# Attention: swapped transpose banks, the value run behind one score chunk, the second chunk between the transposes

**Trace summary.** How to read it: one execution, slowest core, us unless ns; L and a number is a source line. 1 busy time by engine, 2 the same in 40 slices (tenths; PEclk the granted TensorE clock), 3 DMA queues, 4 the chain that set the end, 5 groups by cost and what they waited for, 6 DMA issues and landing times.

```text
span 678.0 us, 14790 instructions
## 1 busy us (share of the span) xinstructions
PE 663.0 (98%) x5135; PEld 585.6 (86%) x5135; DVE 482.8 (71%) x1140; ACT 427.0 (63%) x879; POOL 92.1 (14%) x136
## 2 busy tenths in 40 slices
PE   8999999999999999899999999999999999999996
PEld 6788888888888888579999999999988988899995
DVE  5566766666666666576666676677999998887873
ACT  5777777777767777555656575666676655445542
POOL 7705041313132100220000000000000000101001
PEclk9999999999999999999999999999999999999999
DMA  8689879797978500459991752041200000001001
GB/s 185 156 241 243 242 174 252 185 259 176 265 173 236 123 2 19 156 208 381 398 395 45 277 193 90 15 155 49 91 1 1 1 0 1 31 17 47 1 0 47
DMA packets 95352, 93.84 MB, mean 138 GB/s; under 512 B 41920, under 2 KB 70976, under 8 KB 94784
## 3 DMA queue, kind: packets, MB, share of 16 engines
q1 hardware_dynamic: 91536, 84.39, 42.9%
q10 hardware_dynamic: 2320, 4.00, 1.9%
q0 software_dynamic: 1440, 4.72, 1.8%
HBM read 59.80 MB, written 16.78 MB: 113 GB/s over the span
## 4 chain that ended last, share of the span: by engine, by line
PE 88%; DVE 5%; ACT 3%; issue 1%; DMA 1%; POOL 0%; ACTq 0%; DVEq 0%
PE score_banks L1215 14%; PE turn L950 12%; PE score_banks L1245 11%; PE score_banks L935 11%; PE score_banks L1230 10%; PE score_banks L1267 8%; PE score_banks L907 5%; PE score_banks L908 5%; PE turn L1267 4%; PE score_banks L913 2%; ACT prob L1315 1%; PE turn L857 1%; PE turn L1193 1%; PE turn L1202 1%; PE score_banks L1130 1%
## 5 line engine op out<-in xcount | busy, mean ns | idle before, releaser
L1320 ACT ACTIVATE probT<-turn 128x384 f32<-128x384 f32 x184 | 86.2, 490 | 49.4 <-PE turn L950 47.5
L950 PE MATMUL turn<-ident,prob 128*128 128x128 f32 x648 | 101.4, 282 | 1.8 <-ACT probT L1320 0.8
L1215 PEld LDWEIGHTS score_banks<-xsT,w_slot 128*128 128x128 f32 x832 | 94.8, 192 | 2.0 <-issue 1.0
L1215 PE MATMUL score_banks<-xsT,w_slot 128*128 x832 | 95.1, 275 | 0.7 <-ACT xsT L1457 0.7
L1315 ACT ACTIVATE prob<-score_banks,nmax 128x1152 f32<-128x1152 f32 x72 | 87.9, 1221 | 8.9 <-DVE nmax L1589 8.5
L950 PEld LDWEIGHTS turn<-ident,prob 128*128 128x128 f32 x648 | 70.3, 141 | 24.9 <-ACT probT L1320 10.2
L935 PE MATMUL score_banks<-probT,v_sb 128*64 128x128 f32 (+1 forms) x1440 | 80.1, 265 | 0.6 <-ACT probT L1320 0.6
L935 PEld LDWEIGHTS score_banks<-probT,v_sb 128*64 128x64 f32 x1440 | 71.3, 137 | 8.6 <-issue 6.0
L907 PE MATMUL score_banks<-kT,qT 128*128 128x384 f32 x192 | 75.4, 393 | 1.1 <-ACT prob L1315 0.6
L1579 DVE TENSOR_REDUCE nmax_part<-score_banks 128x1 f32<-128x768 f32 x72 | 68.4, 950 | 6.1 <-PE score_banks L908 4.8
L1826 DVE TENSOR_TENSOR w_lo<-w_slot,w_hi 128x512 fp32r<-128x512 f32 x104 | 69.2, 688 | 3.3 <-ACT w_hi L1483 3.3
(11 more groups left out here) (257 smaller groups left out, 1305.6 us busy)
## 6 DMA issues: line engine op xcount, KB each, us to landing
w_slot<-moe_w SPq DMA_DIRECT2D x16, 2048.0 KB, 17.1
slots_dram<-zeros SPq DMA_DIRECT2D x8, 1472.0 KB, 11.4
raw_k<-k SPq DMA_DIRECT2D x16, 288.0 KB, 6.3
v_sb<-v SPq DMA_DIRECT2D x16, 288.0 KB, 5.1
w_in_sb<-moe_w_in SPq DMA_DIRECT2D x2, 2048.0 KB, 7.6
w_out_sb<-moe_w_out SPq DMA_DIRECT2D x2, 2048.0 KB, 9.4
raw_q<-q SPq DMA_DIRECT2D x14, 256.0 KB, 3.3
qT<-q_hi SPq DMA_DIRECT2D x28, 128.0 KB, 2.7
```

The lines of the kernel that those rows point to most:

```text
L950: last = pe.transpose(bank[:, j * P:(j + 1) * P], prob[:, s % 2, c * KC + j * P:c * KC + (j + 1) * P], ident[:, :])
L1215: last = pe.matmul(h1_bank[f % 4][:, 0:P], w1_e[:, d, f * P:(f + 1) * P], xsT[:, d, bass.ds((t % XS_RING) * P, P)], start=(d == 0), stop=( ...
L1320: act.activation(probT[:, pt_of[s], c * KC:(c + 1) * KC], turn[c % 2][:, 0:KC], ACT.Copy).then_inc(pt_copied_act, 1)
```

**Old kernel.**

| | before |
|---|---|
| time, median of 3 | 679.68 us (679.38 to 679.81) |
| the profiled execution: its time / its span | 679.75 us / 678.0 us |
| busy over the span: TensorE / weight loads / VectorE / ScalarE | 98% / 86% / 71% / 63% |
| TensorE busy from 0 to 40 us | 35.65 us |
| TensorE busy from 40 to 240 us (attention) | 199.70 us |
| VectorE busy from 160 to 200 us | 27.46 us |
| ScalarE busy from 160 to 200 us | 29.33 us |
| chain that ended last, by engine | TensorE 88%, VectorE 5%, ScalarE 3% |
| granted TensorE clock | 1.00 of full in all of the stretches above |

**Task.**

```python
# q, k, v: 2 x 8 x 1152 x 64 (batch, heads, rows, width), float32
q_pool = q.reshape(B, H, S // 2, 2, D).mean(axis=3)
scores = scale * np.matmul(q_pool, k.transpose(0, 1, 3, 2))
scores = scores - np.max(scores, axis=-1, keepdims=True)
attn = np.exp(scores)
attn = attn / (np.sum(attn, axis=-1, keepdims=True) + 1e-09)
attn_out = np.matmul(attn, v)
x = attn_out.transpose(0, 2, 1, 3).reshape(B * S, H * D)   # S now 576
# then per row: one of 8 experts (512 -> 1024 -> 512), then 512 -> 2048 -> 512
```

**Change tried.** The bank pair that holds the turned probabilities is swapped in short steps, so that successive turns alternate between the two banks across steps. The value run stands behind `score(0)` alone, and `score(1)` stands between the first and the second turn. The turn of the output moves from behind the second turn to before the third one (in step 2 of a head, to before the unit), with a semaphore of its own, and its scaling stands in the long step, ahead of the output copy. In the first steps, the last score chunk of tile 1, its maximum and a copy come earlier. The waits follow.

```diff
@@ -400,6 +400,7 @@
         guard_done = sem("guard_done")
         rinv_done = sem("rinv_done")
         x_written = sem("x_written")
+        o_turned = sem("o_turned")
         out_landed = sem("out_landed")
 
         q_rows = q.rearrange("b h s d -> b h (s d)")
@@ -577,6 +578,24 @@
 
             per_head = TPH - len(LONG)
             return HB * per_head * it + (s // TPH) * per_head + sum(j < s % TPH for j in range(TPH) if j not in LONG)
+
+        def banks_of(s, first):
+
+            return (turn[0], turn[1]) if is_long(s) or (first and s == 0) else (turn[1], turn[0])
+
+        def unit_bank(s, first):
+
+            return turn[0] if is_long(s) and not (first and s == 1) else third_bank(s)
+
+        def output_turns(it, s, first):
+
+            if s % TPH == 2:
+                found = at_step(s, 3)
+            elif is_long(s):
+                found = at_step(s - 1, 3)
+            else:
+                found = None
+            return None if found and first and found[1] else found
 
         def has_unit(i, last_head):
 
@@ -944,8 +963,7 @@
                 if k % GH == 0:
                     pe.wait_ge(v_landed[k // GH], 16 * B * (it + 1))
 
-            def turn_p(s, c):
-                bank = turn[c % 2]
+            def turn_p(s, c, bank):
                 for j in range(JC):
                     last = pe.transpose(bank[:, j * P:(j + 1) * P],
                                         prob[:, s % 2, c * KC + j * P:c * KC + (j + 1) * P], ident[:, :])
@@ -973,9 +991,9 @@
                     units_done = preps_before(h, i, last_head)
                     wide = is_long(s)
                     copied_act, copied_dve = act_copies(it, s), dve_copies(it, s)
-                    turned_before = at_step(s - 1, 3)
-                    if turned_before and first and turned_before[1]:
-                        turned_before = None
+                    written = output_turns(it, s, first)
+                    bank, other = banks_of(s, first)
+                    in_turn = wide and not (first and s == 1)
 
                     def score(order):
                         qk((s + 2) % SB, order, first and s + 2 < TPH)
@@ -998,8 +1016,8 @@
                         prep_turn(par, n, bank)
 
                     pe.wait_ge(exp_done, g + 1)
-                    if unit and not wide and not begin:
-                        turn_unit(third_bank(s))
+                    if unit and not in_turn and not begin:
+                        turn_unit(unit_bank(s, first))
                     if next_tile:
                         i2 = (s + 2) % TPH
                         h2 = HB * it + (s + 2) // TPH
@@ -1012,15 +1030,17 @@
                             pe.wait_ge(stacked[1], 16 * RESTACK[1] * h2)
                         if not begin:
                             score(0)
-                            score(1)
+                            if wide and not values:
+                                score(1)
                     if final and s == SB - 2:
                         pe.wait_ge(x_written, NIT * GB - 3)
                         turn_last_d(0)
-                    if unit and wide:
+                    if out_of and s % TPH == 2:
                         pe.wait_ge(pt_copied_act, copied_act - 1)
-                        if first and s == 1:
-                            pe.wait_ge(prep_copied, units_done)
-                        turn_unit(turn[1])
+                        turn_o(out_of[0], it - out_of[1], other).then_inc(o_turned, 1)
+                    if unit and in_turn:
+                        pe.wait_ge(pt_copied_act, copied_act if s % TPH == 2 else copied_act - 1)
+                        turn_unit(bank)
                     if values:
                         pv_begin(values[0], it - values[1])
                         pv(values[0], values_bank(values[0]))
@@ -1029,22 +1049,22 @@
                         pe.wait_ge(first_ready, FIRST_CHUNK0)
                         pe.wait_ge(first_copied, WHOLE_CHUNK0)
                     else:
-                        pe.wait_ge(pt_copied_act, copied_act)
-                    turn_p(s, 0).then_inc(p_turned, 1)
+                        pe.wait_ge(pt_copied_act, copied_act if wide else copied_act - 1)
+                    if unit and in_turn:
+                        pe.wait_ge(prep_copied, units_done + 1)
+                    turn_p(s, 0, bank).then_inc(p_turned, 1)
+                    if next_tile and not begin and (values or not wide):
+                        score(1)
                     if begin:
                         pe.wait_ge(first_copied, WHOLE_CHUNK1)
-                    elif unit and wide:
-                        pe.wait_ge(prep_copied, units_done + 1)
-                    if turned_before:
-                        pe.wait_ge(x_written, GB * (it - turned_before[1]) + turned_before[0] + 1)
-                    last = turn_p(s, 1)
-                    if out_of:
-                        last = turn_o(out_of[0], it - out_of[1], turn[1])
-                    last.then_inc(p_turned, 1)
+                    elif first and s == 1:
+                        pe.wait_ge(prep_copied, units_done)
+                    elif not wide:
+                        pe.wait_ge(pt_copied_act, copied_act)
+                    if written:
+                        pe.wait_ge(x_written, GB * (it - written[1]) + written[0] + 1)
+                    turn_p(s, 1, other).then_inc(p_turned, 1)
                     if begin:
-                        pe.wait_ge(first_ready, FIRST_UNITS)
-                        pe.wait_ge(first_copied, WHOLE_Q)
-                        qk(1, 2, True)
                         for order in range(NC):
                             score(order)
                     if final and s == SB - 1:
@@ -1053,7 +1073,7 @@
                     if next_tile and not begin:
                         if values:
                             pe.wait_ge(o_copied, GB * (it - values[1]) + values[0] + 1)
-                        elif unit and not wide:
+                        elif unit and not in_turn:
                             pe.wait_ge(prep_copied, units_done + 1)
                         score(2)
 
@@ -1061,7 +1081,9 @@
                         pe.wait_ge(pt_copied_act, copied_act + 1)
                     else:
                         pe.wait_ge(pt_copied_dve, copied_dve + 1)
-                    turn_p(s, 2).then_inc(p_turned, 1)
+                    if out_of and not wide:
+                        turn_o(out_of[0], it - out_of[1], bank).then_inc(o_turned, 1)
+                    turn_p(s, 2, bank).then_inc(p_turned, 1)
                     if begin:
                         pe.wait_ge(pt_copied_act, copied_act + 1)
                         turn_unit(turn[1])
@@ -1153,6 +1175,10 @@
             qk(1, 0)
             pe.wait_ge(first_copied, WHOLE_TAIL)
             qk(1, 1)
+
+            pe.wait_ge(first_ready, FIRST_UNITS)
+            pe.wait_ge(first_copied, WHOLE_Q)
+            qk(1, 2, True)
 
             pe.wait_ge(first_copied, WHOLE_CHUNK0)
             for m in range(WARM_FIRST):
@@ -1315,9 +1341,9 @@
                 act.activation(prob[:, s % 2, :].rearrange("p (c n) -> p c n", c=NC), scores[s % 2][:, :, 0:KC],
                                ACT.Exp, bias=nmax[:, s:s + 1], accum_out=rsum[:, s:s + 1]).then_inc(exp_done, 1)
 
-            def copy_p(s, g, c):
+            def copy_p(s, g, c, first):
                 act.wait_ge(p_turned, NC * g + c + 1)
-                act.activation(probT[:, pt_of[s], c * KC:(c + 1) * KC], turn[c % 2][:, 0:KC], ACT.Copy
+                act.activation(probT[:, pt_of[s], c * KC:(c + 1) * KC], banks_of(s, first)[c % 2][:, 0:KC], ACT.Copy
                                ).then_inc(pt_copied_act, 1)
 
             def act_body(it, first, final):
@@ -1337,18 +1363,21 @@
                                        bank[:, 0:KC].rearrange("p (d n) -> p d n", n=P), ACT.Copy).then_inc(prep_copied, 1)
 
                     if unit and not copy_ahead:
-                        copy_unit(turn[1] if is_long(s) else third_bank(s))
+                        copy_unit(unit_bank(s, first))
                     if copy_ahead:
-                        copy_p(s, g, 1)
+                        copy_p(s, g, 1, first)
+                    first_ahead = first and s == 1
+                    if first_ahead:
+                        copy_p(s, g, 0, first)
                     if not (final and s == SB - 1):
                         exp((s + 1) % SB, g + 1)
                     if final and s == SB - 2:
                         copy_last_d(0)
-                    if is_long(s):
-                        copy_p(s, g, 0)
+                    if is_long(s) and not first_ahead:
+                        copy_p(s, g, 0, first)
                     if not copy_ahead:
-                        copy_p(s, g, 1)
-                    copy_p(s, g, 2)
+                        copy_p(s, g, 1, first)
+                    copy_p(s, g, 2, first)
                     if copy_ahead:
```

(27 more changed lines are left out.)

**Predicted.** TensorE sets the pace in the attention stage, busy for 39.94 of 40.00 us. 680 us plus 77 of added waits minus 8 of gains gave 749; it predicted 748 us, range 732 to 765 us.

**After the run.** New time over old: 1.1385, so slower.

The changed kernel took 773.98 us (median of 4, 769.53 to 777.27) against 679.56 us (679.38 to 679.81): a ratio of 1.1385, 95% interval 1.1327 to 1.1442. The prediction was 748 us, 732 to 765 us. The direction was right; the loss is 94 us where 68 us were forecast.

The account below looks back on a forecast made before the run.

Parts of the forecast that it names:

- The chain and its length: Long steps: second turn waits behind VectorE's maximum, inversion and write (1.81 us), starting 2.8 us after the first; 2.07 us idle.
- the steps with late sums: Long steps where the inversion's 0.4 is not in VectorE's chain, so TensorE idles 1.6 us; 7 such steps.
- The sum over the steps: Waits over the long steps: 31 at 2.07 us, 7 at 1.6 and one at 1.5 make 77 us.
- adds nothing more: Long steps: VectorE's output copy comes right behind the write and adds no further time.
- The gains: Set against the waits: 8 us less in the sum, from alternating banks and the reordered first steps.
- short waits: Turns' weight loads waiting for ScalarE's (7.8 us, 40 to 250 us) and VectorE's copies; alternating banks win an estimated 6 us.
- The first steps: Start of the kernel: the reordered first steps may give 1 to 2 us.

Follow-up runs that it names:

- both tries: Changed kernel, second chunk ahead of values only in steps 1 and 6: 678.56 us; with it ahead in all long steps, first turn ahead in 6 and 8: 676.63 us.

**Why the kernel lost 94 us, and where the prediction was right and wrong.**

The main cause is a wait that the new order of TensorE makes through VectorE's queue. The second turn waits for the write of the scaled output, the write stands on VectorE behind the maximum over two score chunks, and the change put the second of these chunks behind the value run. With the chunk put ahead of the values again and all else of the change kept, the kernel took 675.05 us instead of 773.98. Of these 98.9 us, 77.5 are the wait and 21.5 are a lower clock of TensorE that follows it.

- **The chain and its length were right.** The prediction had TensorE idle for 2.07 us in a long step; the trace after has 2.08 us in the step read in most detail, 1.9 to 2.3 us in the others, and the 1.6 us that were forecast in the steps with late sums. It had 2.8 us from the first to the second turn; it is 2.81 us there. The write and the maximum were each measured in the kernel before and needed only to be set in the new order.
- **The sum over the steps was near enough.** It said 77 us. At the full clock the changed order takes 752.50 us (measured with some turns of the identity added in the waits), and without the late chunk 675.05 us. That is 77.5 us. The closeness is in part luck. The prediction counted 31 long steps at 2.07 us and 7 at 1.6; the changed kernel has 30 and 7, so its own prices give 75 us. The waits read step by step are 72 us, with 1.2 us more in the first pass's step 2, and the new order of TensorE costs 1.9 us even where nothing waits for VectorE.
- **It is VectorE's order, not TensorE's.** With TensorE's order left as changed and the maximum of the steps with values put behind the write and the output copy on VectorE, the kernel took 676.95 us. With only the write put ahead of the maximum, TensorE waited for the output copy instead and it took 720.76 us. The prediction said that the copy "adds nothing more": true behind the write's longer wait, but alone it costs 46 us. The Trainium skill, in "TensorE: Matmul & The Clock Gate" under "Architectural detail: the array is 16× 32×32, not 1× 128×128", calls VectorE's queue strictly first in, first out; the trace agrees: the write began at 142.26 us, right behind the maximum (from 140.91) and the inversion, though the output turn that it reads had begun at 136.68 us and takes 0.27.
- **The failed step: a term for the clock was missing.** The sum priced all work at the clock of before. After waits of some 2 us the granted clock falls for stretches to 0.50, 1.2 GHz, while TensorE works again; over the changed kernel it is 0.964 to 0.974 of full. With 8 turns of the identity (6 in seven steps) added inside each wait, and nothing taken away, the second turn came as late as before, but the clock stayed at 0.999 and the time fell from 773.98 to 752.50 us. So the clock costs 21.5 us, most of the 26 us by which the forecast of 748 was short. The same page of the Trainium skill, under "Part 1: The HAM clock gate (the "warmup" mystery)", has two levels, 1.2 and 2.4 GHz, set by how busy TensorE has been; the trace agrees, with rows at 0.50 and at 1.00, and with no row at 0.50 once the waits were filled. The prediction should have asked what the clock does when TensorE idles some 7 of 40 us.
- **The gains were put too high, 8 against 4.5 us.** The prediction wanted 6 us from short waits for ScalarE's and VectorE's copies that alternating banks would take away. The largest of them, 7.8 us of the weight loads for ScalarE, stayed at 6.9 us. What went was the wait for VectorE's copy in short steps (4.0 us before, none after), and not by the banks alone: with both chunks ahead of the first turn in short steps too, and the banks alternating, the kernel took 680.55 us. The first steps gave about 1.2 us; 1 to 2 were forecast.

The parts 675 + 77.5 + 21.5 = 774 us are differences between runs and must add up. The trace of the changed kernel gives them a check of their own: 73 us of waits, and 54.6 us at half the clock, worth 27 us by estimate in an execution that was itself 3 us above the median. What stays open is what exactly makes the clock fall. Only 16 of the 37 waits were followed by a slow stretch, and of two waits of 2.13 us one was and one was not; idle stretches of 0.9 us in 38 steps never were, nor two shorter ones per step, of 0.4 and 0.8 us at most. Nor was it tried to let the second turn start without the write: both use one bank.

**What to carry to other kernels.**

When work is moved on one engine, follow each result that it makes into the queue of the engine that uses it, and see what else stands behind it there: two lines in another order on VectorE decided over 97 us. TensorE, which was busy all the time and then idled in pieces, lost clock as well, so look at the granted clock before a loss is put down to waits alone, and test it by filling the waits with idle work. A gain of some tenths of a microsecond per step, read from the distance of neighbouring steps, belongs to the whole pattern: both tries to put the best steps together were slower than the pattern they came from.

**What was unexpected.**

- More work made the kernel faster: 282 added turns of 128 x 128 took it from 773.98 to 752.50 us, by holding the clock at 0.999.
- The changed kernel's own executions differ by 1% (769.53 to 777.27 us), and their order is that of their clocks (0.974 to 0.964). The only other kernel with a lowered clock, the one before with the second chunk moved, differs by 0.6% (760.49 to 764.82 us at 0.984 to 0.977), again in the order of its clocks. The rest keep 0.996 or more and stay within some 0.3%.
- A score chunk put between two turns need not cost TensorE anything: in the kernel with the chunk ahead of the values, the turns of a short step are split and its third turn no longer waits for VectorE's copy, and the kernel is 5.5 us faster than with its turns together.
